# Two expert stages in fp32 on one core: own buffers for h of the last tile but one

### Which function is being tuned?

```python
def _moe_ref(x, w_gate, w_noise, noise, w1, w2):      # N=3072, D=512, E=8, F=1024; top 2
    ...
    for e in range(E):
        for k in range(2):
            mask = top2[:, k] == e
            ...
            h = np.maximum(x[mask] @ w1[e], 0.0)
            out[mask] += top2_w[mask, k, None] * (h @ w2[e])
def _moe2_ref(x, w_gate, w1, w2):                     # the same sizes, top 1
    ...
        xe = x[mask]
        h = np.maximum(xe @ w1[e], 0.0)
        ye = h @ w2[e]
        out[mask] = gate_w[mask, None] * ye
```

### What does the change do?

Both stages get two more SBUF tiles, `h_hi_end` and `h_lo_end`, which only tile m uses. Since buffers are chosen when the program is built, the round of tile m is taken out of the loops of ScalarE and VectorE and written out behind them; the loops run to m-1. `high_h(m)` no longer waits for `l2_done`. `high_h(m+1)`, which writes the common `h_hi`, waits for the second product of m-1 where it waited for that of m.

```diff
+            self.h_hi_end = sb("h_hi_end", [P, FC, P], F32R)
+            self.h_lo_end = sb("h_lo_end", [P, FC, P], F32R)
...
-    def second_product(self, pe, t):
+    def second_product(self, pe, t, end=False):
...
+        h_hi, h_lo = (self.h_hi_end, self.h_lo_end) if end else (self.h_hi, self.h_lo)
...
-    def high_h(self, act, t):
+    def high_h(self, act, t, last=None, end=False):
         s = self.s
-        act.wait_ge(s("l2_done"), t + 1)
+        if not end:
+            act.wait_ge(s("l2_done"), (t if last is None else last) + 1)
         act.wait_ge(s("moved"), t * (16 * QB) + 16 * QB)
...
-    def low_h(self, dve, t):
+    def low_h(self, dve, t, end=False):
...
     def vector_loop(self, dve, begin, m):
         s, before, middle = self.s, self.routes.before, self.routes.middle
-        with dve.Fori(begin, m + 1) as t:
+
+        def tile(t, end=False):
             frm, mid, to = self.counts(dve, t, (before, t), (middle, t), (before, t + 1))
...
-            self.low_h(dve, t)
+            self.low_h(dve, t, end)
+
+        with dve.Fori(begin, m) as t:
+            tile(t)
+        tile(m, end=True)
...
     def scalar_loop(self, act, begin, m):
-        with act.Fori(begin, m + 1) as t:
+
+        def tile(t, end=False):
             self.high_x(act, t + 2)
             self.park(act, t + 1)
-            self.high_h(act, t)
+            self.high_h(act, t, end=end)
             self.weigh(act, t - 1)
             self.fetch(act, t + 1)
-        self.high_h(act, m + 1)
+
+        with act.Fori(begin, m) as t:
+            tile(t)
+        tile(m, end=True)
+        self.high_h(act, m + 1, last=m)
         self.weigh(act, m)
         self.weigh(act, m + 1)
...
-        self.second_product(pe, m)
+        self.second_product(pe, m, end=True)
         self.second_product(pe, m + 1)
```

More of the change, by code:

```diff
@@ L1587, in second_product @@
         self.product(pe, self.ps_y[:, :],
-                     [(self.h_hi[:, fc, :], self.h_lo[:, fc, :],
+                     [(h_hi[:, fc, :], h_lo[:, fc, :],
                        weights[:, at + fc // 2, (fc % 2) * 512:(fc % 2 + 1) * 512],
@@ L1613, in high_x @@
         act.activation(self.x_hi[:, :, :], self.ps_x[:, :, :], ACT.Copy).then_inc(self.s("x_high"), 1)
-    def high_h(self, act, t):
+    def high_h(self, act, t, last=None, end=False):
         s = self.s
-        act.wait_ge(s("l2_done"), t + 1)
+        if not end:
+            act.wait_ge(s("l2_done"), (t if last is None else last) + 1)
         act.wait_ge(s("moved"), t * (16 * QB) + 16 * QB)
         act.nop(nofuse=True)
-        act.activation(self.h_hi[:, :, :].rearrange("p c (a q) -> p c a q", a=QB),
+        act.activation((self.h_hi_end if end else self.h_hi)[:, :, :].rearrange("p c (a q) -> p c a q", a=QB),
                        self.h_moved[:, :, :, :].rearrange("p a c q -> p c a q"), ACT.Relu).then_inc(s("h_high"), 1)
@@ L1656, in low_h @@
             cols = slice(a * QR, (a + 1) * QR)
-            last = dve.scalar_tensor_tensor(out=self.h_lo[:, :, cols], in0=self.h_moved[:, a, :, :], scalar=0.0,
-                                            in1=self.h_hi[:, :, cols].bitcast(F32), op0=ALU.max, op1=ALU.subtract)
+            last = dve.scalar_tensor_tensor(out=h_lo[:, :, cols], in0=self.h_moved[:, a, :, :], scalar=0.0,
+                                            in1=h_hi[:, :, cols].bitcast(F32), op0=ALU.max, op1=ALU.subtract)
         last.then_inc(s("h_split"), 1)
```

### What does the profiler show before the change?

One profiled execution on the slowest core, in us unless ns is written; L12 is line 12 of the kernel. 1 busy time (PEld: TensorE's weight loads), 2 busy tenths in 40 slices (PEclk: granted clock), 3 DMA queues, 4 the chain that ended last, 5 costly groups with the idle time before them and its releaser, 6 DMA issues. The chain is left out here.

```text
span 1199.1 us, 29641 instructions
## 1 busy us (share of the span) xinstructions
PE 1085.7 (91%) x7899; PEld 890.3 (74%) x7900; DVE 641.6 (54%) x1322; ACT 282.5 (24%) x544; POOL 297.7 (25%) x432
## 2 busy tenths in 40 slices
PE   5888797999999999999999999745699999999994
PEld 4777675888888888888888888633577888878783
DVE  2776686564553634535555355137286236566850
ACT  3565411212212212122122122134012122121211
POOL 1003113332232323223322322200122223223331
PEclk9978799999999999999999999878699999999998
DMA  8988865786675866856767575361377537777951
GB/s 338 376 300 277 311 232 150 226 236 185 209 214 133 233 182 189 226 146 202 221 182 228 142 205 144 88 176 44 116 258 242 175 131 234 237 238 232 304 171 51
DMA packets 123884, 245.38 MB, mean 205 GB/s; under 512 B 14366, under 2 KB 67758, under 8 KB 123856
## 3 DMA queue, kind: packets, MB, share of 16 engines
q1 hardware_dynamic: 45504, 112.25, 27.5%
q10 hardware_dynamic: 61728, 90.25, 22.7%
q0 software_dynamic: 16624, 42.54, 16.0%
HBM read 169.39 MB, written 76.39 MB: 205 GB/s over the span
## 5 line engine op out<-in xcount | busy, mean ns | idle before, releaser
L1549 PE MATMUL moe_ps_y<-weights,moe_h_hi 128*128 (+1 forms) x640 | 260.4, 407 | 15.5 <-DVE moe_h_lo L1657 15.0
L1549 PE MATMUL moe_ps_h<-weights,moe_x_hi 128*128 (+1 forms) x640 | 254.1, 397 | 20.4 <-DVE moe_x_lo L1638 20.4
L1551 PE MATMUL moe_ps_y<-weights,moe_h_lo 128*128 (+1 forms) x640 | 252.2, 394 | 0.0
L1550 PE MATMUL moe_ps_y<-weights,moe_h_hi 128*128 (+1 forms) x640 | 252.1, 394 | 0.0
L1551 PE MATMUL moe_ps_h<-weights,moe_x_lo 128*128 (+1 forms) x640 | 252.0, 394 | 0.0
L1550 PE MATMUL moe_ps_h<-weights,moe_x_hi 128*128 (+1 forms) x640 | 251.8, 393 | 0.0
L1657 DVE SCALAR_TENSOR_TENSOR moe_h_lo<-moe_h_moved,moe_h_hi 128x256 fp32r<-128x256 f32 x320 | 114.4, 421 | 245.5 <-ACT moe_h_hi L1621 245.5
L1621 ACT ACTIVATE moe_h_hi<-moe_h_moved 128x1024 fp32r<-128x1024 f32 x80 | 84.9, 1062 | 393.9 <-PE moe_ps_y L1551 358.1
L142 DVE TENSOR_TENSOR weights<-stage,weights (+1 forms) x128 | 156.9, 1225 | 20.7 <-DVE weights L140 20.4
L1549 PEld LDWEIGHTS moe_ps_h<-weights,moe_x_hi 128*128 128x128 f32 x640 | 121.9, 190 | 51.6 <-issue 21.2
L1549 PEld LDWEIGHTS moe_ps_y<-weights,moe_h_hi 128*128 128x128 f32 x640 | 121.9, 190 | 41.3 <-issue 14.7
(11 more groups left out here) (228 smaller groups left out, 788.1 us busy)
## 6 DMA issues: line engine op xcount, KB each, us to landing
stage<-in_w SPq DMA_DIRECT2D x128, 512.0 KB, 4.4
h_d<-moe_h_turned ACTq DMA_DIRECT2D x80, 512.0 KB, 3.2
moe_h_moved<-h_d ACTq DMA_DIRECT2D x320, 128.0 KB, 3.3
v_sb<-in_v SPq DMA_DIRECT2D x24, 520.0 KB, 4.6
k_sb<-in_k SPq DMA_DIRECT2D x24, 512.0 KB, 5.6
x_d<-zero SPq DMA_DIRECT2D x26, 256.0 KB, 4.6
q_sb<-in_q SPq DMA_DIRECT2D x24, 256.0 KB, 4.3
x_d<-x_sb ACTq DMA_DIRECT2D x24, 256.0 KB, 5.0
```

The costliest lines, as they stand in the source:

```text
L1549: pe.matmul(out, a_hi, b_hi, start=(i == 0), stop=False)
L1550: pe.matmul(out, a_hi, b_lo, start=False, stop=False)
L1551: mm = pe.matmul(out, a_lo, b_hi, start=False, stop=(i == len(parts) - 1))
```

### How long did it take before?

| what | value |
|---|---|
| time, median of 3 runs | 1202.39 us (1201.0 to 1207.66) |
| the profiled execution's own time | 1200.85 us |
| its span | 1199.1 us |
| TensorE matmul busy | 1085.7 us (91%) |
| VectorE, ScalarE, GpSimd busy | 641.6, 282.5, 297.7 us |
| `h_hi` activation, x80 | 84.9 us, mean 1062 ns |
| `h_lo` operation, x320 (four a tile) | 114.4 us, mean 421 ns |
| idle of TensorE before `ps_y` matmuls that ended with `h_lo` | 15.0 us |

### What happened to the run time?

Change in run time: -1.1%.

| | before | changed |
|---|---|---|
| median, first group of runs | 1205.03 us (1201.0 to 1208.19, 4 runs) | 1189.97 us (1186.37 to 1196.38, 4 runs) |
| ratio, 95% interval | | 0.9894 [0.9862, 0.9925] |
| median, second group (on another occasion) | 1203.3 us (1198.89 to 1212.45, 23 runs) | 1190.07 us (1189.24 to 1197.28, 6 runs) |
| ratio, 95% interval | | 0.9908 [0.9878, 0.9937] |
| the profiled execution's own time, its span | 1200.85, 1199.1 us | 1191.14, 1189.5 us |

A forecast was written before the change was run, and what follows sets the result against it. TensorE was taken to bound both stages, idling at their ends. Stage 1's 3.5 to 4.5 us and stage 2's 2.2 to 3.8 summed to about 7 us less, hence 1195.4 us, range 1191.5 to 1199.5 in 8 of 10 cases.

The forecast's parts named there:

- What bounds the ends: At both stages' ends: h of m and m+1 falls under the preceding products; each seam keeps about 1.25 us, giving at most 1.8.
- The clock: First matmuls after a seam ran slowly (0.79 us for one); shorter gaps may give back a microsecond or two more.
- The scatter in stage 1: Stage 1's end: weighing m waits for a 7.15 us scatter, back at 768.0; the stage gains 3.5 to 4.5 us.
- Stage 2: Stage 2's end: last product starts near 1178.8, or 1180.5 with a slow fetch, instead of 1182.62; 2.2 to 3.8 us gained.
- the fetch: Stage 2, h of m+1: out near 1171.7, landed about 4.2 us later at 1175.9; 6 us as the bad case.
- The way to a slower kernel: ScalarE and VectorE entering written-out code: some 4 us per entry, both stages, 16 less 7, 1211 us; chance of slower 0.06.

### Why was the prediction right in its direction and short in its size?

The main cause: in the kernel before, TensorE stood idle about 3.07 us at each of four seams (before the second products of tiles m and m+1, in both expert stages), and behind three of them its granted clock fell, so that the 24 matmuls of a product took 7.3 us instead of 5.75. The change cut the idle to 1.35 to 1.70 us and the clock stayed at 1.00 in all four products. The ends of the two stages are 11.2 us shorter in the trace: 6.5 us by idle and 4.7 us by the clock. The kernel went from 1205.0 to 1190.0 us, ratio 0.9894 [0.9862, 0.9925], which is 12.8 us less (9.0 to 16.6), and 0.9908 in a second group of runs, 11.1 us less. The forecast was 1195.4 us, which is 7 us less than the 1202.4 us known then, a range of 1191.5 to 1199.5 and a chance of 0.57 for a gain over 0.5%; the direction was right, and the median fell 1.5 us below the range. The 7 us fit the idle, 6.5 us measured; the clock, which the sum left out, is what it lacked.

- **What bounds the ends: right.** It was said that h of tiles m and m+1 would be rounded and split under the product before, and that each seam would keep the weighing of the single `ps_y`, about 1.25 us. Measured: 1.36, 1.35 and 1.36 us. The fourth seam keeps 1.70 us, since the fetch of h of the last tile (h is turned in blocks by a trip through DRAM) lands last; this limit was named too. The start of the product of m in stage 1 was worked out to within 0.2 us (760.3 forecast; 762.12 measured, less the 1.68 us by which that stage's end came later, is 760.4).
- **The clock: mechanism named, size wrong.** The forecast gave the faster matmuls behind a seam "a microsecond or two more" on top of its sum. They were worth 4.7 us, 3.2 in stage 1 and 1.5 in stage 2. The trace of the kernel before held it: three products of 7.3 us at a granted clock of 0.77 and one of 5.74 at 1.00, so 1.5 to 1.6 us apiece. The forecast cited only the first matmul of one product and set no stretch beside another. Two runs show that the idle is the cause. With 11 useless matmuls in each idle stretch of the kernel before, all its waits kept and one added for a buffer that these matmuls read, all four products ran at 1.00 and the kernel took 4.9 us less (ratio 0.9959 [0.9932, 0.9987]). With the changed kernel's weighings held back by scratch work until TensorE idled 2.7 us again, all four products were slow, and the two ends took 52.8 us against the 52.5 of the kernel before (timed: 1200.63 us, ratio 0.9979 [0.9958, 1.0001]).
- **The scatter in stage 1: term too large.** The forecast had the last product of stage 1 wait for a scatter that was back only 7.15 us after its issue, and took 3.5 to 4.5 us for stage 1. In the changed kernel it was back in 5.7 us (issued at 762.54, the row copy that follows it at 768.23), and stage 1 gained 6.6 us. One difference stands in the traces: before, the four DMAs that fetch h of the last tile were issued 0.08 us behind this scatter, and in the changed kernel 1.04 us ahead of it. That this is the cause was not tried. The scatters are nearly the limit all the same. When TensorE's seams were cut further, by a second `ps_y` bank and own buffers for the last h, stage 1 gave only 0.6 us more and its last weighings waited for GpSimd.
- **Stage 2: sized right but for the clock.** 2.2 to 3.8 us were forecast (its own starts, 1178.8 and 1180.5 against 1182.62, give 2.1 to 3.8). The start of the last product moved by 3.1 us, and one fast product more made it 4.6. The term that moved within the range is the fetch: 4.2 us were taken from issue to landing, with 6 as the bad case, and in the changed kernel the activation that waits for it starts 5.3 us after its issue (1166.31 to 1171.58).
- **The way to a slower kernel did not happen.** The worry was that each engine would pay a DMA trip of about 4 us when it enters written-out code, 16 us in all. With the rounds written out and the waits of before kept, the kernel took 1203.58 us against 1204.21, ratio 1.0003 [0.9976, 1.0031].

What stays open: why the clock stayed up behind one idle time of 3.09 us in the kernel before and one of 3.06 us in another run, and fell behind one of 2.12 us. Of the 18 second products at these seams, in all traces, that stood behind an idle time of 2.73 us or more, 16 were slow; of 20 behind one of 1.93 us or less (four of them what was left behind the useless matmuls), none. So whether a given execution of the kernel before has three or four slow products is not foreseen by this account.

### What carries over to other kernels?

An idle time of the bounding engine at the seam between a loop and its tail can cost TensorE more than its own length: price the matmuls behind it at both granted clocks, from stretches of equal work in the same trace. Where a loop's last rounds have nothing to overlap with, buffers of their own for that one round are enough, and the written-out round was free here. Before cutting such a seam further, look at who hands back the buffer behind it: in stage 1 that was the chain of scatters, and in stage 2, without that limit, the same further step gave 2.2 us more in the trace.

### What did the runs show of the hardware?

Adding 44 matmuls whose results nothing reads made the kernel 4.9 us faster, since the granted clock of TensorE stayed at 1.00 through stretches where it had fallen to the lower of its two levels for a part (mean 0.77). The Trainium skill, page "TensorE: Matmul & The Clock Gate", Part 1, puts it that "activity releases the throttle". This run agrees. A product whose clock had fallen cost 1.5 to 1.6 us more in most cases (7.3 against 5.74 us), and 2.9 us more in one (8.60 us at a mean clock of 0.64, in the kernel with the rounds only written out).

The time of a scatter that adds into DRAM differed for the same amount of data: from its issue to the next row copy 7.15 us for one and 5.68 us for the next in one trace of the kernel before (761.77 to 768.92, and 772.15 to 777.83), 5.69 and 5.65 us in the changed kernel. What makes the difference was not tried, but in the traces it goes with a fetch beside it. Of the scatters of tiles m-1 and m at the end of stage 1, two in each of the ten traces, four had the four DMAs of a fetch of h issued 0.08 or 0.09 us behind them and took 6.42 to 7.15 us. For the other 16 the last fetch had gone out at least 1.0 us earlier; 15 of them took 5.65 to 6.23 us and one 6.86.
